# A shorter VectorE loop with constant waits, and a subtraction moved from GpSimd to VectorE

**Profiler page.** The page is one execution under the profiler, slowest core; times in us unless marked ns, Lnnn a source line. Parts: engine busy times, 40 slices in busy tenths (PEclk is TensorE's granted clock), DMA queues, the critical chain, the costliest instruction groups (busy, mean ns, idle before and its releaser), DMA issues. The chain is left out here.

```text
span 2719.4 us, 77561 instructions
## 1 busy us (share of the span) xinstructions
PE 2493.3 (92%) x21132; PEld 2139.0 (79%) x21133; DVE 1572.5 (58%) x5399; ACT 1138.1 (42%) x2732; POOL 841.9 (31%) x825
## 2 busy tenths in 40 slices
PE   6999529999999999999999959999999999999997
PEld 3666418888788878787878848888888888888886
DVE  5776767878788877788878843333333333333332
ACT  1555655555554555455555522323232222323232
POOL 0577643333333333333333311211111121212111
PEclk9999759999999999999999979999999999999999
DMA  8675753443333333333433742121212121221210
GB/s 265 214 241 167 257 151 74 104 103 102 98 102 99 98 91 101 100 99 93 104 100 83 237 140 52 48 52 47 52 46 52 46 54 44 51 50 48 49 47 23
DMA packets 332979, 270.86 MB, mean 100 GB/s; under 512 B 264705, under 2 KB 287245, under 8 KB 327313
## 3 DMA queue, kind: packets, MB, share of 16 engines
q1 hardware_dynamic: 298480, 163.89, 24.1%
q0 software_dynamic: 30944, 87.54, 10.1%
q10 hardware_dynamic: 3392, 17.84, 1.8%
HBM read 117.14 MB, written 101.87 MB: 81 GB/s over the span
## 5 line engine op out<-in xcount | busy, mean ns | idle before, releaser
L1463 PE MATMUL m_y_ps<-wall,m_h 128*128 x9888 | 1140.3, 276 | 49.7 <-DVE m_h L1674 24.2
L1439 PE MATMUL m_h_ps<-m_xT,wall 128*128 128x256 f16 x9888 | 1116.3, 273 | 37.6 <-DMA m_xT<-m_xparts 22.4
L1463 PEld LDWEIGHTS m_y_ps<-wall,m_h 128*128 128x128 f16 x9888 | 958.4, 98 | 195.3 <-issue 63.7
L1439 PEld LDWEIGHTS m_h_ps<-m_xT,wall 128*128 x9888 | 968.9, 98 | 152.9 <-issue 38.4
L1538 ACT ACTIVATE m_h<-m_h_ps 128x512 f16<-128x512 f32 x824 | 479.7, 599 | 883.2 <-PE m_h_ps L1439 881.5
L1674 DVE SCALAR_TENSOR_TENSOR m_h<-m_h_ps,m_h 128x512 f16<-128x512 f32 x824 | 550.2, 688 | 380.2 <-ACT m_h L1538 368.5
L1865 POOL DMA_INDIRECT out<-m_xout,m_dest x206 | 200.3, 972 | 908.1 <-ACT m_xout L1550 874.8
L1865 POOL DMA_INDIRECT rows<-m_xout,m_dest x206 | 229.8, 1115 | 490.7 <-DVE m_xout L1680 457.4
L535 POOL DMA_INDIRECT rows<-rowbuf,dest x192 | 206.5, 1076 | 91.1 <-issue 44.8
L1849 POOL TENSOR_TENSOR m_xparts<-m_xin,m_xparts 128x512 f16<-128x512 f32 x103 | 115.7, 1123 | 313.0 <-ACT m_xparts L1531 313.0
L1567 ACT ACTIVATE m_sq<-m_y_ps 128x256 f32<-128x256 f32 x206 | 77.1, 379 | 266.9 <-PE m_y_ps L1463 266.9
(11 more groups left out here) (226 smaller groups left out, 1746.2 us busy)
## 6 DMA issues: line engine op xcount, KB each, us to landing
m_xin<-rows SPq DMA_DIRECT2D x103, 258.0 KB
m_wf<-in_moe_w SPq DMA_DIRECT2D x32, 512.0 KB, 5.7
w_parts<-m_wparts SPq DMA_DIRECT2D x16, 1024.0 KB, 8.9
wall<-w_parts ACTq DMA_DIRECT2D x16, 1024.0 KB, 4.9
wall<-in_moe_w SPq DMA_DIRECT2D x28, 512.0 KB, 6.8
wall<-in_x_direct SPq DMA_DIRECT2D x7, 1536.0 KB, 11.5
wall<-in_x_mirror POOLq DMA_DIRECT2D x7, 1536.0 KB, 13.2
w2t<-in_w_turned SPq DMA_DIRECT2D x16, 512.0 KB, 4.0
```

The costliest lines, as they stand in the source:

```text
L1439: last = t.matmul(h_ps[:, f // 2, f % 2, :], w[:, wp, c, f * P:(f + 1) * P], xT[:, par, xp, c, :], start=(n == 0), stop=(n == 3 * KC - 1))
L1463: last = t.matmul(y_ps[:, r, 0:cols], h[:, par, hp, f, r * P:(r + 1) * P], w[:, wp, f, 0:cols], start=(n == 0), stop=(n == 3 * FC - 1))
```

**Starting point.**

- median of 3 runs: 2713.8 us (2711.67 to 2718.27)
- profiled execution: 2721.19 us, span 2719.4 us
- TensorE matmul busy: 2493.3 us (92%)
- VectorE busy: 1572.5 us (58%)
- ScalarE busy: 1138.1 us (42%)
- GpSimd busy: 841.9 us (31%)
- TensorE busy in 1000 to 1300 us (first layer): 281.74 of 300 us
- VectorE busy in 1000 to 1300 us: 239.62 of 300 us
- TensorE busy in 2000 to 2300 us (second layer): 300.00 of 300 us

**Reference program.**

```python
x = np.fft.fft(np.fft.fft(x, axis=1), axis=2).real      # (8, 3072, 256)
x = x.reshape(24576, 256)
# expert layer 1: gate logits = x @ w_gate, one expert of 8 per row
for e in range(8):
    h = np.maximum(x[mask_e] @ w1[e], 0.0)              # 256 -> 1024
    out[mask_e] = gate_w[mask_e, None] * (h @ w2[e])    # 1024 -> 256
# expert layer 2: the same with its own weights; logits from normalised rows,
# xn @ en.T / tau, with xn = x / (norm(x) + 1e-6)
```

**Modification.** VectorE takes over the subtraction of the rows' low halves (`x_part`) and runs it in step b for block b+2, between the low halves of the hidden values and the last part of the routing; GpSimd keeps the square root and the scatter, and its loop now holds all blocks but the first. VectorE's loop over experts with a body of twelve blocks becomes two nested loops, over experts and over the two weight matrices, with a body of six blocks; group 0 is no longer written out ahead of the loop. The chain semaphores are cleared at the end of each chain, so their waits compare with constants; the three waits of the positions join the block's chain. The exponent of the second weight matrix, which was a constant of the unrolled body, is now a factor (1 or a power of two) read from a small tile, one more operation per weight matrix.

```diff
-    def end(self):
+    def end(self, again=False):
         assert self.n == self.per, (self.n, self.per)
+        if again:
+            self.eng.sem_clear(self.sem)
...
-    EP = 22 if first_layer else 1
+    EP = 25 if first_layer else 1
...
+            def x_part(b, par):
+                dve.wait_ge(sm["x_hi"], b + 1)
+                v.tensor_tensor(xparts[:, par, :, D:], xin[:, par, :, 0:D], xparts[:, par, :, 0:D],
+                                ALU.subtract).then_inc(sm["x_lo"], 1)
...
             def epilogue_a(b, par, total=None):
-                ch = Chain(dve, sm["ep"], EP, b)
+                ch = Chain(dve, sm["ep"], EP, 0)
...
             def epilogue_c(b, par, m):
-                ch = Chain(dve, sm["ep"], EP, b)
+                ch = Chain(dve, sm["ep"], EP, 0)
                 ch.n = 16
-                pos = Chain(dve, sm["pos"], 3, b)
...
-                pos.step(v.tensor_tensor(rt[:, 4, 0, :], base[:, 1, :], r_ps[:, 0:E], ALU.add))
+                ch.step(v.tensor_tensor(rt[:, 4, 0, :], base[:, 1, :], r_ps[:, 0:E], ALU.add))
...
-                ch.end()
+                ch.end(again=True)
...
             def step(b, par, m, up=True, turn=True, ep=True, total=None):
...
+                if first_layer and (not isinstance(b, int) or b + 2 < NB):
+                    x_part(b + 2, par)
                 if ep and first_layer:
                     epilogue_c(b - 2, par, m - 1)
                     rows_low(b - 2, par)
...
+                    scale_of_sumsq(ch, nc, wmax[:, 3:4], W1EXP, wmax[:, 4:5])
+                    ch.step(v.tensor_scalar(wmax[:, 3:4], wmax[:, 3:4], wexp[:, bass.ds(q, 1)], None, ALU.mult))
...
-                group(0)
-                with dve.Fori(1, E) as e:
-                    group(e)
+                with dve.Fori(0, E) as e:
+                    with dve.Fori(0, 2) as q:
+                        for i in range(STEPS):
+                            step(GROUP * e + STEPS * q + (4 + i), i % 2, STEPS * e + (STEPS // 2) * q + (2 + i // 2),
+                                 total=2 * e + q if i == 2 else None)
+                            weight(e, q, i)
...
         def _(pool):
-            def x_part(b, par):
-                pool.wait_ge(sm["x_hi"], b + 1)
-                gp.tensor_tensor(xparts[:, par, :, D:], xin[:, par, :, 0:D], xparts[:, par, :, 0:D],
-                                 ALU.subtract).then_inc(sm["x_lo"], 1)
...
                     gp.tensor_tensor(sc[:, 6, :], sc[:, 5, :], small[:, 28:30], ALU.pow).then_inc(sm["root"], 1)
-                    if ahead:
-                        x_part(b + 4, par)
                     pool.wait_ge(sm["ready"], b + 1)
```

More of the change, by code:

```diff
@@ L1283, in moe_phase @@
         wmax = sb("wmax", [P, 6])
+        wexp = sb("wexp", [P, 2])
         wscale = k["wscale"]
@@ L1315, in moe_phase @@
             "sp_passed", "x_hi", "x_lo", "rows_hi", "rows_lo", "rows_end", "sumsq", "root", "fac", "exp", "cnt", "tri",
-            "pos", "ready", "w_in0", "w_in1", "w_sumsq", "w_all", "w_scale", "w_hi", "w_lo", "w_out", "dvW", "winv",
+            "exps_in", "ready", "w_in0", "w_in1", "w_sumsq", "w_all", "w_scale", "w_hi", "w_lo", "w_out", "dvW", "winv",
             "table", "table_ps", "pad_out", "pad_out_sp")
     sm = {n: sem(f"m{layer}_" + n) for n in names}
-    EP = 22 if first_layer else 1
+    EP = 25 if first_layer else 1
     def at(tensor_slice, idx):
@@ L1703, in epilogue_a @@
                 if total is not None:
[L1705 to L1708, removed]
+                    dve.wait_ge(sm["w_all"], total + 1)
+                    tot = Chain(dve, sm["dvW"], SSTEPS + 1, 0)
                     tot.step(v.tensor_scalar(wmax[:, 4:5], w_tot, SSTINY, None, ALU.max))
@@ L1742, in epilogue_c @@
             def epilogue_c(b, par, m):
-                ch = Chain(dve, sm["ep"], EP, b)
+                ch = Chain(dve, sm["ep"], EP, 0)
                 ch.n = 16
-                pos = Chain(dve, sm["pos"], 3, b)
                 rid = tailB[:, :, 1]
                 dve.wait_ge(sm["tri"], b + 1)
-                pos.step(v.tensor_tensor(rt[:, 4, 0, :], base[:, 1, :], r_ps[:, 0:E], ALU.add))
-                pos.step(v.tensor_tensor(base[:, 1, :], base[:, 1, :], r_ps[:, E:2 * E], ALU.add))
-                pos.step(v.tensor_tensor(rt[:, 4, 1, :], rt[:, 4, 0, :], rt[:, 3, 0, :], ALU.add))
-                pos.end()
+                ch.step(v.tensor_tensor(rt[:, 4, 0, :], base[:, 1, :], r_ps[:, 0:E], ALU.add))
+                ch.step(v.tensor_tensor(base[:, 1, :], base[:, 1, :], r_ps[:, E:2 * E], ALU.add))
+                ch.step(v.tensor_tensor(rt[:, 4, 1, :], rt[:, 4, 0, :], rt[:, 3, 0, :], ALU.add))
                 ch.step(v.scalar_tensor_tensor(rt[:, 2], rt[:, 4], 1.0, rt[:, 3], ALU.add, ALU.mult))
@@ L1787, in step, with weight @@
                     dve.wait_ge(sm["tail_end"], b - (NB - 1) + 1)
-            def weight(e, i):
-                q, i = i // STEPS, i % STEPS
+            def weight(e, q, i):
                 if i == 2:
[L1793 to L1796, removed]
+                    ch = Chain(dve, sm["dvW"], SSTEPS + 1, 0)
+                    ch.n = 1
+                    scale_of_sumsq(ch, nc, wmax[:, 3:4], W1EXP, wmax[:, 4:5])
+                    ch.step(v.tensor_scalar(wmax[:, 3:4], wmax[:, 3:4], wexp[:, bass.ds(q, 1)], None, ALU.mult))
+                    col = wscale[:, 2:4, :].rearrange("p q e -> p (q e)")[:, bass.ds(E * q + e, 1)]
                     v.tensor_copy(col, wmax[:, 3:4]).then_inc(sm["w_scale"], 1)
+                    ch.end(again=True)
                 if i in (3, 4):
-                    dve.wait_ge(sm["w_hi"], 2 * (2 * e + q) + i - 2)
+                    dve.wait_ge(sm["w_hi"], 4 * e + 2 * q + (i - 2))
                     half = slice((i - 3) * HALF, (i - 2) * HALF)
-                    v.scalar_tensor_tensor(wparts[:, 1, half], wf[:, q, half], wmax[:, 3:4], wparts[:, 0, half],
+                    v.scalar_tensor_tensor(wparts[:, 1:2, half], wf[:, bass.ds(q, 1), half], wmax[:, 3:4], wparts[:, 0:1, half],
                                            ALU.mult, ALU.subtract).then_inc(sm["w_lo"], 1)
@@ L1805, in _ @@
                 v.memset(xout[:, :, :, ROW:], 0.0).then_inc(sm["rows_end"], 1)
+                v.memset(wexp[:, 0:1], 1.0)
+                v.memset(wexp[:, 1:2], float(2 ** (W2EXP - W1EXP))).then_inc(sm["exps_in"], 1)
+                dve.wait_ge(sm["exps_in"], 1)
+            if first_layer:
+                x_part(0, 0)
+                x_part(1, 1)
             tails(0, 0, 0)
@@ L1844, in _, with block_out @@
             gp = nc.gpsimd
-            def x_part(b, par):
-                pool.wait_ge(sm["x_hi"], b + 1)
-                gp.tensor_tensor(xparts[:, par, :, D:], xin[:, par, :, 0:D], xparts[:, par, :, 0:D],
-                                 ALU.subtract).then_inc(sm["x_lo"], 1)
-            def block_out(b, par, ahead=True):
+            def block_out(b, par):
                 if first_layer:
@@ L1871, in _ @@
                 pool.wait_ge(sm["rows_end"], 1)
-                for b in range(4):
-                    x_part(b, b % 2)
             block_out(0, 0)
             rest = 1
-            last = 4 if first_layer else 0
-            with pool.Fori(0, (NB - rest - last) // 2) as j:
+            with pool.Fori(0, (NB - rest) // 2) as j:
                 block_out(2 * j + rest, 1)
                 block_out(2 * j + (rest + 1), 0)
-            for b in range(NB - last, NB):
-                block_out(b, b % 2, ahead=False)
             pool.wait_ge(sm["sc0"], 32 * ((NB + 1) // 2))
```

**Effect.** Slower: a run takes 1.1% more time than it did.

| | time | against the kernel before (95% interval) |
|---|---|---|
| kernel before | 2716.03 us | |
| changed kernel | 2745.73 us (2744.64 to 2749.37) | 1.0113 [1.01, 1.0126] |

The account below looks back on a forecast made before the run. TensorE was taken as the limit, often waiting for VectorE; 0.68 - 0.54 - 0.32 = -0.18 us per block over 96 looped blocks gave -17 us, with perhaps a little more from saved register work: 2693 us, range 2664 to 2738.

Parts of the forecast that it names:

- half the body "may stay loaded and jump back for little": VectorE's long loop: its 3.83 us idle jump per twelve blocks, 0.32 us per block, may go with a six-block body.
- The strongest way to the other side: VectorE's loop: six-block body doesn't stay loaded, jump paid twice as often, 0.46 us per block on TensorE's path, 2758 us.
- The chance given to slower: Whole kernel: chance 0.26 that the change makes it slower, against 0.58 faster and 0.16 within 0.3%.
- The subtraction: VectorE, per block: 0.68 us added by the moved subtraction, up to 0.54 us back from the ended collision with GpSimd.
- The prediction's sum: VectorE: 0.68 - 0.54 - 0.32 = -0.18 us per block, times 96 looped blocks, -17 us.
- 96 looped blocks: Number of blocks in VectorE's loop by which the prediction multiplied its -0.18 us per block.
- 26 us of TensorE's waits: TensorE, 600 us with 51 blocks: 17.4 + 8.6 us before matmuls following VectorE's count, 0.51 us per block.
- a ceiling of 49 us: Most the change could gain: TensorE's 0.51 us wait per block times 96 looped blocks.
- VectorE has no room to make up for a delay: VectorE nearly as full as TensorE in the first expert layer, so its own delay isn't caught up for several blocks.

**Why the prediction was wrong.**

**The main cause.** The changed kernel is slower because VectorE's outer loop jumps back over code that lies badly, not because of what the loop does. With 112 idle instructions put ahead of the loop on VectorE and nothing else changed, the kernel took 2711.1 us instead of 2745.7 us, 0.998 [0.9971, 0.999] of the kernel before instead of 1.0113 [1.01, 1.0126]. That is 34.7 us, more than the whole loss of 30 us. With 5 idle instructions it took 2774.3 us. At each of the seven outer jumps back VectorE stood idle for 5.5 to 5.7 us, and for 1.8 to 2.3 us when the loop was shifted by 112 places: about 3.6 us more. TensorE then waited 2.4 to 3.04 us for the count of a block, and behind six of the seven jumps a group of 48 matmuls was slow as well: it took 7.1 to 8.0 us instead of 5.58, and the granted clock had a mean of 0.68 to 0.83 of 2.4 GHz over ten microseconds (behind one jump 0.50, that is 1.2 GHz, for four microseconds). Over the run the matmuls took 2504.0 us with the stall and 2492.7 us without it: so some 11 of the 34.7 us are slower matmuls and the rest is waiting; 34.7 us over seven jumps is 5.0 us each.

**The step that failed: half the body "may stay loaded and jump back for little".** The prediction took 3.83 us per twelve blocks out of the sum for this, 0.32 us per block. Half of it was right: at the inner jump the body of 350 instructions did stay loaded, and VectorE idled only 1.54 us. But the outer jump stands three instructions behind the inner one, and in the changed kernel the two lay on either side of a border. All eight kernels with the six-block loop fit one rule: borders every 128 instructions (a packet of the instruction queue has 8 KB, and an instruction takes 64 bytes), and a jump back stalls when the code from its target to the jump touches four such stretches of code, not when it touches three. The place of the borders was fitted to six of them, after a first guess had failed (a shift by 150 places was to bring 2705 to 2718 us and took 2766.3); with the rule, 2705 to 2718 us were forecast for the shift by 112, and 2745 to 2775 us for a shift by 40 of the kernel with the first twelve blocks written out, which had taken 2706.1 us; 2711.1 and 2758.6 us were measured. The counts of instruction packets agree. Each stalled jump brings about five of them: (95 - 61) / 7 = 4.9 for the changed kernel against its copy shifted by 112, (135 - 61) / 15 = 4.9 for the shift by 5; and all 34 that the changed kernel has more fall in the stretch of its loop (70 instead of 36 between 460 and 1560 us). That the loop needs exactly these stretches is inferred from places and packets; borders every 64 instructions, with six stretches against seven, would fit the same runs, and the border itself is seen in no trace.

The Trainium skill (Runtime: NRT & Kernel Launch, Instruction fetch mechanics) gives the sort of stall, a taken branch whose target is in neither of two loaded pages, but with pages of 16 KiB, 256 instructions. With the border between 1235 and 1238 and pages of that size, the loop shifted by 150 places, from 1032 to 1388, lies in two pages and would not stall. It stalled at every jump (4.0 to 4.7 us idle) and took 2766.3 us, so here the measurement decides for the finer grid. The kernel with twelve blocks written out and 40 idle instructions says the same: its loop, from 1536 to 1892, would lie in two such pages, and it stalled at every jump.

**The strongest way to the other side was the right one, in two thirds of its size.** The prediction said that if the body didn't stay loaded, the jump would be paid twice as often: 2758 us, 44 us more than before; 30 us were measured. In the changed kernel one jump in two stalled, at 5.5 instead of 3.8 us; where all fifteen stalled, the kernel took 2774.3 us. Nothing in the profile of the kernel before could tell where the new loop would lie, and that decided it, so the outcome was partly luck. But by the rule above the odds were against the change: the loop with both jumps takes 357 places, and it touches only three stretches of 128 when it begins at one of the first 28 places of a stretch (an estimate from the rule alone). The chance given to slower, 0.26, was too low.

**The subtraction was mis-sized, on the safe side.** The prediction put it at 0.68 us added and up to 0.54 us given back, a cost of 0.14 us per block. With the stalls absent in both, the nested loop took 2711.1 us (0.998 [0.9971, 0.999]) with the subtraction on VectorE and 2721.9 us (1.0026 [1.0013, 1.0039]) with it on GpSimd: moving it saves about 11 us, 0.1 us per block. Two terms were off. The subtraction holds up VectorE for 0.60 us from its start to the start of the next operation, not 0.68. And GpSimd's subtraction held up two small operations and not one: 702 instead of 228 ns and 330 instead of 160 ns, together 0.64 us. That makes the move free; what it gains beyond this was not taken apart. The Trainium skill (SBUF — State Buffer, SBUF: two separate sides) has VectorE and GpSimd share a pair of ports under an exclusive lock: a GpSimd operation, or a VectorE operation in a mode with two ports or (against a GpSimd operation that reads SBUF) with two SBUF inputs, holds it for the whole instruction, and the other waits. The operation of 702 ns beside a GpSimd subtraction agrees; that it is this lock was not tested.

**The size of the gain was wrong even where nothing stalls.** The prediction's sum was -17 us; well placed, the change gives 0.998, about -4 us (2711.1 against 2715.3 us in the same comparison). Three things were off. First, a loaded loop doesn't jump for nothing: the inner jump leaves 1.5 us and the outer one 1.8 to 2.3 us ahead of the next block, where an ordinary block start behind a block without weight work leaves 0.9 us in the same trace. Second, the prediction counted 96 looped blocks, but twelve of them were written out before and had no jump behind them. They took 132.5 us then (435.91 to 568.38 us) and 138.2 us in the well placed loop (436.61 to 574.77 us); written out again, they took 134.8 us (431.75 to 566.50 us), so 3.4 of the 5.7 us are the loop's and the rest stays open. Later groups of twelve gained only 2.0 us each (140.1 us, now 138.1 us): seven times that, less 5.7 us, is 8 us. The two profiled executions differ by 7.1 us (spans of 2719.4 and 2712.3 us), the medians by 4. Third, the prediction took 26 us of TensorE's waits in 600 us as waits for VectorE's count, and a ceiling of 49 us from them. The trace puts 17.4 of these down to ScalarE, and they didn't go with the count's wait: that went from 8.6 us to 18.0 in the changed kernel and 4.7 in the well placed one, they from 17.4 to 20.1 and 13.6. How far they follow VectorE was not tested.

**What was right.** TensorE waits for VectorE's count here, and VectorE has no room to make up for a delay: the wait for the count rose from 8.6 to 18.0 us in 600 us when VectorE's idle time at block starts rose from 41.1 to 51.7 us. With the loop placed well, the wait fell to 4.7 us and VectorE's idle time there to 30.5 us in the same 600 us, and with the twelve blocks written out as well the kernel took 2706.1 us (0.9975 [0.9963, 0.9986]). Writing them out thus brings at most a few microseconds; its interval overlaps that of the loop placed well.

**What stays open.** How much the constant waits gave by themselves was not tried alone. With the old loop of twelve blocks, constant waits and the subtraction on VectorE the kernel took 2707.8 us (0.9975 [0.9965, 0.9985]), so a nested loop placed well and the old loop can't be told apart.

**What to carry to other kernels.**

A loop on an engine that others wait for has a cost that its source doesn't show: look at the idle time ahead of the first operation of each pass, and at the count of instruction packets, and compare the jumps with each other before anything is said of the body. When a variant comes out slower or faster by one per cent without a row that says why, shift the loop by a few dozen idle instructions and measure again; only what survives the shift belongs to the change. Leave room: a body that should stay loaded has to do so together with the jumps of every loop around it.

**What the runs showed of the hardware that was not expected.**

Five instructions that run once, ahead of a loop, changed the time of the whole kernel by 29 us (2745.7 to 2774.3 us), and 112 of them by -35 us. A stalled jump back of a 350-instruction loop leaves 4.0 to 5.8 us of idle time on VectorE and brings about five packets of instructions; one of a 690-instruction loop (the old body of twelve blocks with the constant waits) leaves 3.8 to 4.1 us. A wait of 3.04 us on TensorE was followed by a stretch with a mean granted clock of 0.68, and a group of 48 matmuls in it took 2.4 us longer; after waits of 2.4 to 2.9 us at five other jumps such a group took 1.5 to 1.7 us longer, and after one of 2.7 us no longer than usual. So the seven stalls, 3.6 us each beyond a loaded jump, cost 5.0 us each here: a stall on another engine can cost more than its own length.
